# Decayed linear attention under a feed-forward layer: four insertions a block put together into two

### What is the reference?

```python
def _attn_ref(q, k, v, alpha):                       # 4 batches, 8 heads, 768 positions, head size 48
    for t in range(S):
        state = alpha[:, :, t, :, None] * state + np.einsum('bhd,bhe->bhde', k[:, :, t], v[:, :, t])
        y[:, :, t] = np.einsum('bhd,bhde->bhe', q[:, :, t], state)

def _moe_ref(x, w_in, w_out):                        # 3072 tokens, 384 -> 2048 -> 384
    h = x @ w_in
    g = np.where(h >= 1, h, np.where(h <= -1, 0.0, (h + 1) ** 2 / 4))
    return g @ w_out

def _moe2_ref(x, w_in, w_out):                       # the same sizes
    h = x @ w_in
    return np.maximum(0.01 * h, h) @ w_out
```

### Which lines change?

TensorE does `turn` and `scores` one right after the other in a block's first slot, and `kv` and `mix` one right after the other in its third; the second and fourth slots hold layer matmuls alone. VectorE's order follows: the mask comes ahead of the second scan, and the additions to the state move from the third slot into the fourth, ahead of the low part of x. No instruction is added or taken away.

```diff
@@ VectorE, after gate_step(T, s)
                     if s % 4 == 0 and n + 1 < BLOCKS:
                         scan_h(n + 1)
                     if s % 4 == 1:
+                        mask_step(n)
                         if n + 1 < BLOCKS:
                             scan_g(n + 1)
-                        mask_step(n)
-                    if s % 4 == 2:
-                        if n + 1 < BLOCKS:
-                            kh_step(n + 1)
+                    if s % 4 == 2 and n + 1 < BLOCKS:
+                        kh_step(n + 1)
+                    if s % 4 == 3:
                         if n < LAST:
                             add_step(n)
-                    if s % 4 == 3:
                         x_step(n)
@@ TensorE, after up(T, s)
                     if T < TILES - 1:
                         n = B * (T + 1) + s // 4
-                        if s % 4 == 0 and n < LAST:
-                            turn(n)
-                        if s % 4 == 1:
+                        if s % 4 == 0:
+                            if n < LAST:
+                                turn(n)
                             scores(n)
-                        if s % 4 == 2 and n < LAST:
-                            kv(n)
-                        if s % 4 == 3:
+                        if s % 4 == 2:
+                            if n < LAST:
+                                kv(n)
                             mix(n)
                     if s >= LAG:
                         down(T, s - LAG)
```

### Where does the old version spend its time?

The page is one execution under the profiler, slowest core; times in us unless marked ns, Lnnn a source line. Parts: engine busy times, 40 slices in busy tenths (PEclk is TensorE's granted clock), DMA queues, the critical chain, the costliest instruction groups (busy, mean ns, idle before and its releaser), DMA issues.

```text
span 951.1 us, 13564 instructions
## 1 busy us (share of the span) xinstructions
PE 919.4 (97%) x5328; PEld 725.1 (76%) x5328; DVE 533.8 (56%) x650; ACT 299.9 (32%) x515; POOL 236.2 (25%) x165
## 2 busy tenths in 40 slices
PE   4699999999999999999999899999999999999997
PEld 3577777777777777777777688788788787787786
DVE  7697867766776877587477542342332333332322
ACT  2243233223223222322344432332332332332322
POOL 4687633333343333333233310000000000000000
PEclk9599999999999999999999999999999999999999
DMA  6533211221211121210123300100100100100000
GB/s 222 194 118 111 95 46 45 92 65 45 79 56 45 46 78 46 78 67 1 67 67 118 98 1 1 66 1 1 67 1 0 67 1 1 68 0 1 34 1 33
DMA packets 21086, 52.83 MB, mean 56 GB/s; under 512 B 2336, under 2 KB 2336, under 8 KB 21024
## 3 DMA queue, kind: packets, MB, share of 16 engines
q1 hardware_dynamic: 21024, 51.98, 16.7%
HBM read 42.53 MB, written 9.44 MB: 55 GB/s over the span
## 4 chain that ended last, share of the span: by engine, by line
PE 92%; DVE 3%; issue 1%; ACT 1%; POOL 0%; DMA 0%; ACTq 0%; SPq 0%; DVEq 0%
PE acc L547 43%; PE hid L534 41%; PE att L591 4%; PE att L568 2%; DVE g_lo L463 1%; PE att L578 1%; PE att L556 1%; DVE act_t L445 0%; DMA a_in<-alpha_dram 0%; ACT act_v L299 0%; POOL wo_lo L145 0%; DVE qk_in L400 0%; DVE x_lo L437 0%; POOL wi_lo L145 0%; DVE g_t L394 0%
## 5 line engine op out<-in xcount | busy, mean ns | idle before, releaser
L547 PE MATMUL acc<-g_hi,wo_hi 128*128 128x512 f32 x576 | 236.4, 410 | 5.2 <-DVE g_lo L463 5.2
L534 PE MATMUL hid<-x_hi,wi_hi 128*128 128x512 f32 x576 | 229.5, 398 | 2.9 <-DVE x_lo L429 2.9
L534 PE MATMUL hid<-x_lo,wi_hi 128*128 128x512 f32 x576 | 228.6, 397 | 0.0
L534 PE MATMUL hid<-x_hi,wi_lo 128*128 128x512 f32 x576 | 228.1, 396 | 0.0
L547 PE MATMUL acc<-g_hi,wo_lo 128*128 128x512 f32 x576 | 227.9, 396 | 0.0
L547 PE MATMUL acc<-g_lo,wo_hi 128*128 128x512 f32 x576 | 227.4, 395 | 0.0
L456 DVE TENSOR_TENSOR g_f<-hid,act_v 128x512 f32<-128x512 f32 x96 | 66.4, 691 | 271.2 <-ACT act_v L302 271.2
L264 POOL TENSOR_TENSOR g_lo<-g_f,g_hi 128x512 fp32r<-128x512 f32 x80 | 104.3, 1304 | 240.6 <-ACT g_hi L310 240.6
L299 ACT ACTIVATE act_v<-hid,half_bias 128x512 f32<-128x512 f32 x96 | 66.1, 688 | 288.9 <-PE hid L534 288.9
L547 PEld LDWEIGHTS acc<-g_hi,wo_hi 128*128 128x128 f32 x576 | 108.1, 188 | 42.1 <-DVE g_lo L463 13.1
L302 ACT ACTIVATE act_v<-hid 128x512 f32<-128x512 f32 x96 | 57.6, 600 | 249.4 <-PE hid L534 249.4
(11 more groups left out here) (45 smaller groups left out, 520.4 us busy)
## 6 DMA issues: line engine op xcount, KB each, us to landing
raw<-w_dram SPq DMA_DIRECT2D x32, 384.0 KB, 3.1
a_in<-alpha_dram SPq DMA_DIRECT2D x24, 258.5 KB, 3.6
qk_in<-k_dram SPq DMA_DIRECT2D x24, 256.0 KB, 2.8
qk_in<-q_dram SPq DMA_DIRECT2D x24, 256.0 KB, 2.7
v_in<-v_dram SPq DMA_DIRECT2D x24, 256.0 KB, 3.2
x_scratch<-o_sb SPq DMA_DIRECT2D x6, 768.0 KB, 5.2
qk_in<-x_scratch SPq DMA_DIRECT2D x6, 768.0 KB, 5.5
out_dram<-o_sb SPq DMA_DIRECT2D x6, 768.0 KB, 4.0
```

Of the source, the lines that this page charges most:

```text
L534: last = nc.tensor.matmul(hid[:, s % 2, :], wt[:, f, s * P:(s + 1) * P], x[:, T % 2, f, :], start=(f == 0 and n == 0), stop=(f == KD - 1 a ...
L547: last = nc.tensor.matmul(acc[:, o, :], wt[:, s, o * P:(o + 1) * P], g[:, s % GB, :], start=(s == 0 and n == 0), stop=(s == NF - 1 and n = ...
```

### What were the times without the change?

| | |
|---|---|
| time, median of 3 runs | 953.03 us (952.75 to 953.59) |
| the profiled execution: its time, its span | 953.13 us, 951.1 us |
| TensorE matmuls, busy | 919.4 us (97%) |
| VectorE, busy | 533.8 us (56%) |
| ScalarE, GpSimd, busy | 299.9 us (32%), 236.2 us (25%) |
| granted TensorE clock, mean | 0.986 of full speed |
| chain that ended last: TensorE, VectorE | 92%, 3% of the span |
| one layer matmul after another in the first layer, start to start | 0.23 us |
| transposes of a block, from their start to the next layer matmul's | 0.36 us |
| longest sum of TensorE's waits on one line | 8.3 us in 3 times (`turn`, for the state) |

### What was predicted before the run?

It took the first layer's stretch as bound by TensorE, 97% busy. Savings up to 6.4 us, offset by waits in 12 blocks and +1.1 us in the last four, summed to about -0.5 to -1 us: 952.2 us, 80% range 948.0 to 955.5.

### Did it help?

The edit cost 1.8% of the run time.

The changed kernel takes 969.71 us (969.12 to 970.05, 4 runs) against 952.89 us (952.52 to 953.59, 4 runs): 1.0175 times as long, 95% interval 1.0157 to 1.0193. That is 16.8 us slower; 952.2 us had been forecast. The profiled execution took 970.05 us, its span is 968.0 us.

A forecast was written before the change was run, and what follows sets the result against it.

The forecast's parts named there:

- The four blocks at a tile's start keep the saving, -1.6 us.: At a tile's start, another down step in front spares four of 16 blocks the scores' wait: -1.6 us.
- Two insertions fewer save up to 0.4 us a block.: Each attention insertion costs TensorE about 0.2 us; two fewer save at most 0.4 a block, 6.4 us over 16.
- TensorE waits about 0.35 us a block for the additions to the state and the low part of x.: Before the scores at the next block's start, TensorE waits about 0.35 us for x_lo, eating the saving in 12 blocks.
- 0.3 us a block in the fifth tile, for the mask.: In the last four blocks, with nothing merged, the output step waits 0.3 us each for gate and mask: +1.1 us.
- The strongest way to the other side, 956.5 us,: In each block, additions, x_lo and mask hold TensorE 0.25 us longer than counted, giving 956.5 us; slower had chance 0.20.

### Why was the prediction wrong?

The forecast was 952.2 us, no change that matters; the changed kernel took 969.71 us where the one before took 952.89. The main cause of the 16.8 us is where the output step was put: one slot earlier it meets, at both ends of each tile, a stretch in which the steady rhythm of the layer doesn't hold. With the output step alone put back in its old slot the kernel took 954.15 us, with it put back only in the first and the last block of each tile 952.65 us, and with VectorE's new order alone 952.53 us.

- *The four blocks at a tile's start keep the saving, -1.6 us.* This is the step that failed. I looked at the transposes there, which indeed have the tile's last `down` steps in front of them, and didn't follow the block on to its output step. The first two steps of a tile have no `down`, so the output step comes about 2 us sooner than elsewhere, while the mask stays behind the second slot's gate: TensorE waits 1.7 us in four tiles and 2.3 us in the fifth. The first blocks of those four cost 6.1 us in place of -1.6, and the fifth tile's 2.4 us: 8.5 us in all, the lowered clock apart. With the mask moved ahead of that gate, and nothing else, the time fell from 969.71 to 958.29 us, and the first blocks of the second to the fourth tile took 16.80 us where they had taken 17.14 before any change: the saving was there, under the wait. With the output step back in the first blocks alone, the time fell to 959.11 us.
- *What the sum left out altogether: the end of a tile.* The output step used to stand behind a tile's last `up`, and its 2.0 us covered the chain from the last gates through `g_hi` to GpSimd's `g_lo`. Taken away from there, it leaves TensorE 1.3 us of waits for `g_lo` and slower starts in each of five tiles; last blocks cost 6.1 us in all, after what their merges save. With the output step back in the last blocks alone the time was 963.08 us and those waits were gone. I had priced the moved work only by where it went, not by what it had hidden where it stood.
- *Two insertions fewer save up to 0.4 us a block.* Half right. Key-value products with the output step save 0.35 us (11.22 to 10.87 us over their two slots). Transposes with scores save nothing: 10.12 us over their slots, merged or not, where nothing is waited for. The forecast took its price from the scores, which start 0.32 us after the last layer matmul, and set it for the transposes too; in the kernel before these start 0.23 us after it, as one layer matmul after another, so their entry had nothing to save. And behind the transposes the scores start 0.53 us after the transposes' start, with nothing to wait for, where a layer matmul starts after 0.36 us.
- *TensorE waits about 0.35 us a block for the additions to the state and the low part of x.* Right in kind: 0.17 us measured (10.29 us merged with the wait, 10.12 without), 0.13 us of it ahead of the transposes, which wait for the additions. So a block between gains 0.17 us, 0.35 saved less 0.17 waited, where 0.05 was forecast, 0.4 less 0.35; the steady state was nearly right. Eight such blocks are 1.4 us.
- *0.3 us a block in the fifth tile, for the mask.* 0.29 us in its two middle blocks; right there, but its first and last blocks cost 2.39 and 1.61 us.
- *The strongest way to the other side, 956.5 us,* spread a few more tenths over every block, and so pointed at the wrong place: the loss lies in 10 of 20 blocks, those at the tiles' ends. The range, 948.0 to 955.5 us, didn't hold it. (The forecast's terms add up to -1.1 us, a little beyond the -0.5 to -1 that it states; that changes nothing.)
- *The lowered clock* (3.1 us in the profiled execution) was in no term of the sum. Half of it, 1.55 us, lies behind a wait that the kernel before has too, at full clock, so that half isn't shown to come from the change; the last section has the rows.

### What carries over to other kernels?

A rhythm read from the middle of a software pipeline says nothing of its first and last steps: before moving an insertion, walk its waits through one whole tile, the steps with missing stages above all. Price the place that the work leaves as well as the one it goes to, since work that looks like a cost may be the cover of a latency chain. Where the chain of waits turns to "issue" on an engine with idle time, as here on GpSimd, its shares no longer say what sets the end; the distances between the steps of the busiest engine do.

### What did the runs show of the hardware?

TensorE's granted clock fell to half, the 1.2 GHz level, after waits of 1.7 and 2.3 us, but not after each of them. The changed kernel, stages in the sixth tile and in the third (us, busy times, then the granted clock as a share of 2.4 GHz, DMA share, GB/s):

```profile
552.00:554.00 2.00, 2.00 (x6) 1.60 (x5) 0.00 (x0) 0.00 (x0) 0.00 (x0) 0.50 0.48 180
231.00:233.50 2.50, 2.50 (x35) 1.92 (x25) 2.46 (x4) 0.00 (x0) 1.18 (x1) 0.50 0.00 0
```

The kernel before, the sixth tile's end, behind the same wait:

```profile
536.00:540.00 4.00, 4.00 (x17) 3.28 (x18) 0.54 (x1) 0.00 (x0) 0.00 (x0) 1.00 0.36 102
```

There TensorE had idled 2.34 us in the one and 2.35 us in the other, ahead of the same matmuls; one went on at half clock and lost 1.55 us, the other kept the full one. Of the eight kernels' profiled executions, each with this wait, four went on at half clock. The same wait of 1.70 us lowered the clock in the changed kernel's third tile (+1.57 us) and not in the first, second or fourth. The wait of 2.31 us in the fifth tile left it at 1.00 there, but with the output step put back in the last blocks alone it was followed by 0.50 (402.0 to 404.5 us, +1.58 us). Which of them is hit isn't explained by the length of the wait; what decides wasn't tried.

The Trainium skill, "TensorE: Matmul & The Clock Gate", section "Part 1: The HAM clock gate (the "warmup" mystery)", knows two states, 1.2 and 2.4 GHz, and says that the gate's timing doesn't start anew with the kernel, so that the same program can meet it differently. The two levels, 0.50 and 1.00, agree with these rows; the rest is consistent with them and not shown.
